# Two small TensorE products per head: stationary operand of 12 columns in place of 128

**Profiler page.** One profiled execution on the slowest core, in us unless ns is written; L12 is line 12 of the kernel. 1 busy time (PEld: TensorE's weight loads), 2 busy tenths in 40 slices (PEclk: granted clock), 3 DMA queues, 4 the chain that ended last, 5 costly groups with the idle time before them and its releaser, 6 DMA issues.

```text
span 767.8 us, 11624 instructions
## 1 busy us (share of the span) xinstructions
PE 732.5 (95%) x3920; PEld 681.7 (89%) x3920; DVE 390.0 (51%) x617; ACT 395.1 (51%) x748; POOL 368.8 (48%) x294
## 2 busy tenths in 40 slices
PE   4699999979999989999999999999999999999997
PEld 3499988969898878999998899899999998999996
DVE  4677999868898854422224333332322214333333
ACT  1278888868898884322235444442322225444442
POOL 5177989878898995222123223231331222322330
PEclk9999999999999999999999999999999999999999
DMA  6756364562516300421122211214311122121112
GB/s 131 173 127 154 78 143 101 118 151 64 129 29 142 93 1 0 124 62 33 44 71 68 82 55 55 85 52 147 100 45 38 42 69 83 55 72 65 55 42 82
DMA packets 81515, 62.56 MB, mean 81 GB/s; under 512 B 28992, under 2 KB 72768, under 8 KB 81472
## 3 DMA queue, kind: packets, MB, share of 16 engines
q1 hardware_dynamic: 81472, 62.02, 30.9%
HBM read 38.81 MB, written 3.15 MB: 55 GB/s over the span
## 4 chain that ended last, share of the span: by engine, by line
PE 55%; issue 2%; POOL 1%; ACT 1%; DVE 1%; DMA 0%; DVEq 0%; POOLq 0%; ACTq 0%
PE banks L680 13%; PE banks L681 13%; PE banks L682 13%; PE banks L1042 5%; PE banks L1043 5%; PE banks L1045 5%; POOL wl L871 1%; DVE g_sb L973 0%; DVE gl L976 0%; DMA out_dram<-out_sb 0%; ACT neg L925 0%; ACT gh L927 0%; ACT wh L903 0%; ACT neg L923 0%; DVE out_sb L984 0%
## 5 line engine op out<-in xcount | busy, mean ns | idle before, releaser
L871 POOL TENSOR_TENSOR wl<-raw,wh 128x1024 fp32r<-128x1024 f32 (+3 forms) x50 | 126.4, 2528 | 317.8 <-ACT wh L903 317.8
L333 POOL TENSOR_TENSOR p_lo<-probs,p_hi 128x384 fp32r<-128x384 f32 x192 | 198.6, 1056 | 56.6 <-ACT p_hi L381 55.2
L380 ACT ACTIVATE probs<-banks 128x384 f32<-128x384 f32 x192 | 95.0, 495 | 42.0 <-PE banks L610 38.3
L482 DVE TENSOR_REDUCE half_max<-banks 128x1 f32<-128x384 f32 x192 | 98.9, 544 | 24.9 <-PE banks L597 23.3
L680 PE MATMUL banks<-xh,wh 128*128 128x384 f32 x288 | 96.4, 335 | 0.8 <-POOL wl L871 0.5
L682 PE MATMUL banks<-xh,wl 128*128 128x384 f32 x288 | 96.2, 334 | 0.0
L681 PE MATMUL banks<-xl,wh 128*128 128x384 f32 x288 | 96.2, 334 | 0.0
L967 DVE TENSOR_SCALAR g_sb<-banks 128x384 f32<-128x384 f32 x64 | 35.5, 557 | 116.6 <-ACT neg L923 116.6
L381 ACT ACTIVATE p_hi<-banks 128x384 fp32r<-128x384 f32 x192 | 94.4, 492 | 0.0
L680 PE MATMUL banks<-yh,wh 128*128 128x384 f32 x256 | 86.0, 336 | 0.0
L682 PE MATMUL banks<-yh,wl 128*128 128x384 f32 x256 | 85.9, 336 | 0.0
(11 more groups left out here) (115 smaller groups left out, 1500.8 us busy)
## 6 DMA issues: line engine op xcount, KB each, us to landing
operands<-wh SPq DMA_DIRECT2D x36, 384.0 KB, 6.8
raw<-in_moe_w SPq DMA_DIRECT2D x36, 256.0 KB, 3.8
raw<-in_moe_w_in SPq DMA_DIRECT2D x32, 256.0 KB, 2.8
raw<-in_moe_w_out SPq DMA_DIRECT2D x32, 256.0 KB, 2.9
wl<-wh SPq DMA_DIRECT2D x12, 384.0 KB, 5.9
q_raw<-in_q SPq DMA_DIRECT2D x16, 192.0 KB, 3.5
k_raw<-in_k SPq DMA_DIRECT2D x16, 192.0 KB, 3.8
v_raw<-in_v SPq DMA_DIRECT2D x16, 192.0 KB, 2.4
```

What stands on the lines that cost most here:

```text
L333: pool.tensor_tensor(p_lo[:, at, :], probs[:, step % RING, :], p_hi[:, at, :].bitcast(FP32), ALU.subtract).then_inc(pl_done, 1)
L380: act.activation(probs[:, step % RING, :], scores, ACT.Exp, scale=SCALE)
L482: dve.tensor_reduce(half_max[:, m % 2, n // 2, n % 2:n % 2 + 1], mx_ps[n % 2][:, 0:HALF], AX.X, ALU.max).then_inc(mx_read, 1)
L871: pool.tensor_tensor(wl[:, j, 0:cols], raw[:, j, 0:cols], wh[:, j, 0:cols].bitcast(FP32), ALU.subtract).then_inc(w_ready, 1)
```

**Old kernel.**

| what | value |
|---|---|
| median of 3 runs | 769.16 us (766.87 to 769.96) |
| the profiled execution: its time, its span | 769.96 us, 767.8 us |
| TensorE matmul busy, share of the span | 732.5 us, 95% |
| VectorE, ScalarE, GpSimd busy | 51%, 51%, 48% |
| TensorE busy between 100 and 150 us / between 200 and 250 us | 49.22 us / 48.95 us |
| VectorE busy in the same two stretches | 44.55 us / 44.81 us |
| granted TensorE clock, 150 to 200 us / 250 to 290 us / other stretches | 0.97 / 0.96 / 1.00 |
| mean weight load of 128x128 for L625, of 128x64 for L626 | 190 ns, 135 ns |
| L655 in the whole trace | 16 matmuls, median 270 ns |
| L660 in the whole trace | 32 records for 16 products, median 275 ns |
| longest wait of L655 for VectorE's `row_max` | 0.9 us, once |
| VectorE waiting for L660 | 8.4 us in 3 waits |

**Task.**

```python
q_bucket = sum((q @ proj > 0) * powers)          # 6 bits
k_bucket = sum((k @ proj > 0) * powers)
scores = where(q_bucket[:, None] == k_bucket[None, :], q @ k.T / 8, -1e9)
attn = exp(scores - max(scores, axis=-1))
attn = attn / (sum(attn, axis=-1) + 1e-9)
x = attn @ v                                      # per head, heads joined to 1536 x 512
h = maximum(maximum(x @ w1, x @ w2), x @ w3)      # 512 -> 768
x = h @ w_out                                     # 768 -> 512
h = x @ w_in                                      # 512 -> 2048
out = where(h > 0, h, exp(minimum(h, 0)) - 1) @ w_out2
```

**Change tried.** The zero padding goes. `ones` becomes 128 x 12 and `row_max` 128 x 24 (two buffers of 12), and the transpose and the sum are issued with these narrow operands and write 12 partitions of PSUM instead of 128. `total` and `empty` are allocated with 14 partitions instead of 128; the matmul that uses them (L633) is written as before and so now has 14 rows instead of 128. VectorE's set-up loses the zeroing of `row_max`, and the constants of `total` are written in another order with one memset less in the chain.

```diff
-        ones = sb("ones", [P, P])
+        ones = sb("ones", [P, ROWS])
...
-        total = sb("total", [P, 2, 2 * D], FP32R)
-        empty = sb("empty", [P, 2, S], FP32R)
+        total = sb("total", [ROWS + 2, 2, 2 * D], FP32R)
+        empty = sb("empty", [ROWS + 2, 2, S], FP32R)
...
-        row_max = sb("row_max", [P, 2, P])
+        row_max = sb("row_max", [P, 2, 2, T])
...
-        mt_all = mx_ps[0][:, HALF:HALF + P]
-        mt_ps = mt_all[0:ROWS, :]
-        sum_all = mx_ps[1][:, HALF:HALF + D]
-        sum_ps = sum_all[0:ROWS, :]
+        mt_ps = mx_ps[0][0:ROWS, HALF:HALF + P]
+        sum_ps = mx_ps[1][0:ROWS, HALF:HALF + D]
...
-                dve.memset(row_max[:], 0.0).then_inc(rows_set, 1)
-                dve.memset(total[:].bitcast(FP32), 0.0).then_inc(rows_set, 1)
+                dve.memset(total[:, :, 0:D].bitcast(FP32), 0.0).then_inc(rows_set, 1)
+                dve.memset(total[:, :, D:2 * D].bitcast(FP32), EPS_LO).then_inc(rows_set, 1)
...
-                        pe.transpose(mt_all, row_max[:, (s.off + 1) % 2, :], ident[:]).then_inc(mt_ready, 1)
+                        pe.transpose(mt_ps, row_max[:, (s.off + 1) % 2, :, :].rearrange("p a t -> p (a t)"),
+                                     ident[:]).then_inc(mt_ready, 1)
...
-                        pe.matmul(sum_all, ones[:], val_sum[:], start=True, stop=True).then_inc(sum_ready, 1)
+                        pe.matmul(sum_ps, ones[:], val_sum[:], start=True, stop=True).then_inc(sum_ready, 1)
```

More of the change, by code:

```diff
@@ L428, in set_totals @@
                 dve.memset(minus[:], -1.0).then_inc(rows_set, 1)
-                dve.memset(row_max[:], 0.0).then_inc(rows_set, 1)
-                dve.memset(total[:].bitcast(FP32), 0.0).then_inc(rows_set, 1)
+                dve.memset(total[:, :, 0:D].bitcast(FP32), 0.0).then_inc(rows_set, 1)
+                dve.memset(total[:, :, D:2 * D].bitcast(FP32), EPS_LO).then_inc(rows_set, 1)
                 dve.wait_ge(rows_set, 19)
                 dve.memset(minus[0:T, :], 0.0).then_inc(rows_set, 1)
-                dve.memset(total[0:ROWS + 2, :, D:2 * D].bitcast(FP32), EPS_LO).then_inc(rows_set, 1)
+                dve.memset(total[0:ROWS + 1, :, D:2 * D].bitcast(FP32), EPS_HI).then_inc(rows_set, 1)
                 dve.wait_ge(rows_set, 21)
-                dve.memset(total[0:ROWS + 1, :, D:2 * D].bitcast(FP32), EPS_HI).then_inc(rows_set, 1)
+                dve.memset(total[0:ROWS, :, D:2 * D].bitcast(FP32), 0.0).then_inc(rows_set, 1)
                 dve.wait_ge(rows_set, 22)
-                dve.memset(total[0:ROWS, :, D:2 * D].bitcast(FP32), 0.0).then_inc(rows_set, 1)
-                dve.wait_ge(rows_set, 23)
                 dve.memset(total[0:T, :, D:2 * D].bitcast(FP32), float(S)).then_inc(rows_set, 1)
@@ L485, in emit @@
                     dve.wait_ge(mx_read, s.count(STEPS, 2 * STEPS))
-                    dve.tensor_reduce(row_max[:, m % 2, 0:ROWS].rearrange("p (a t) -> p a t", a=2),
+                    dve.tensor_reduce(row_max[:, m % 2, :, :],
                                       half_max[:, m % 2, :, :].unsqueeze(1).to_broadcast([P, 2, T, 2]), AX.X, ALU.max
@@ L497, in emit @@
                         dve.wait_ge(consts, 14)
-                        dve.wait_ge(rows_set, 24)
+                        dve.wait_ge(rows_set, 23)
                     rows = operands[m % GROUP][96:96 + ROWS, Q1, :]
```

**Estimate beforehand.** TensorE was taken to bound attention, the first 290 us. Saving 0.10 us in each of 16 slots, 1.6 us, gave 769.2 - 1.6, about 767.6 us; the prediction was 767.8 us, range 764.5 to 772.5 us.

**Effect.** New time over old: 1.012, so slower.

The changed kernel took 777.66 us (median of 4 runs, 777.1 to 780.05) against 769.21 us (median of 4) for the kernel before: ratio 1.012, 95% interval 1.0097 to 1.0144. It is 8.45 us slower, where 767.8 us in a range of 764.5 to 772.5 us was forecast.

A forecast was written before the change was run, and what follows sets the result against it.

The forecast's parts named there:

- That TensorE sets the pace and what happens in line there counts: Attention, first 290 us: TensorE, busy 49.22 of 50 us from 100 to 150 us, sets the pace.
- up to its full length: Attention: what TensorE saves in line is worth at most its whole duration in kernel time.
- L633 has the same moving columns with fewer rows, so I expect no change in it: Closing product of each head half in attention: fewer rows, same moving columns, no change in time expected.
- The estimate of 0.10 us saved per slot by the narrow transpose and the narrow sum: Attention slots, two small products costing 0.34 us: 0.10 us saved per slot, 1.6 us over 16 slots.
- 0.23 us of the step for mostly exposed loading: Transpose and sum in a slot: 0.34 us cost, 0.11 us streaming, remaining 0.23 us mostly exposed weight loading.
- The evidence for it, that the 64-column product with the low part of v (L626) runs with no gap: Attention: 64-column load takes 135 ns against 190 ns for 128, no gap, so changing width costs nothing visible.
- The set-up is worth nothing: Set-up: VectorE saves the 0.27 us memset and some more, but then waits 1.01 us for L597 anyway.
- The named way to a slower time, the clock: Attention: low-clock stretches lengthen, about 3 us, perhaps 5 us more, for 774 us; slower by over 0.5%: chance 0.15.

**Why the prediction was wrong.**

The main cause: two kinds of matmul, the closing product with 14 of 128 rows and the sum of the values with 12 of 128 columns, differ in form from their neighbours, and at each change of form TensorE starts the next weight load only with its own matmul and no longer behind the one that is running (for the closing product 0.30 us of idle time before the load, where there was none). In this kernel nearly all other loads are hidden, and TensorE sets the pace of attention, so the exposed loads are paid for. With the closing product (`total` times `empty`, L633, which ends each of the 32 head halves) cut from 128 to 14 rows and nothing else changed, the kernel took 773.14 us against 768.37 us (+0.66%). With only the transpose and the sum cut from 128 to 12 columns it took 770.98 us against 768.37 us (+0.5%). The whole change gave +1.2% (777.66 against 769.21 us), so the two parts account for it. In a slot, which is one head's turn in the attention pipeline, they add 0.37 and 0.19 us by themselves and 0.57 us together.

1. **That TensorE sets the pace and what happens in line there counts: right for the most part.** Two slots in a row, from transpose to transpose, grew from 16.54 and 15.05 us (from 194.4 us on) to 17.11 and 15.63 us (from 200.2 us on), with the clock granted in full. But "up to its full length" was too simple. Of 12.5 us that the 14-row product adds in line (0.39 us in 32 places), only 4.8 us show. One of the two products of a slot is followed by a wait for ScalarE to empty the bank that the next half needs, and that matmul came 0.57 us behind its neighbour before and 0.18 us with the 14-row product. So about half of the cost fell into slack. The added time at the transpose and the sum has no such wait behind it and showed in full (0.19 us a slot).

2. **"L633 has the same moving columns with fewer rows, so I expect no change in it": this is the step that failed.** The forecast put the 14 rows of the closing product at nothing; by themselves they cost 4.8 us, the larger part of the slowdown. It is true that the product itself is no dearer: issued twice in a row with 14 rows, the second added 0.17 us, as any matmul of 384 columns here. But the first starts 0.27 us behind its neighbour instead of 0.18, the next full-width one 0.37 us behind it instead of 0.18, and the one after 0.28 us later, because at both changes, to 14 rows and back, the load of 128 columns starts only with its own matmul. The number of rows used was taken for a matter of storage, and it decides whether the load is hidden. With 64 rows the distances are the same 0.27, 0.37 and 0.28 us, so it is not the smallness that costs. The Trainium skill, TensorEngine Tiling (Array Packing), Key Properties, says that changing the tiling mode, not just the tile, drains TensorE, and its Available Configurations list 64 and 32 rows as modes of their own. The traces agree: 14 and 64 rows pay, and the 96-row product of the maxima, for which the page lists no mode of its own, follows at 0.17 to 0.18 us.

3. **The estimate of 0.10 us saved per slot by the narrow transpose and the narrow sum: wrong in sign.** The narrow loads are indeed shorter (a load of `ones` took a median of 90 ns instead of 191 ns), but what counts is when they start. The forecast took 0.23 us of the step for mostly exposed loading that a narrow operand would shorten. But the load for the sum was hidden before: in the slot at 211 us it started 0.11 us ahead of its matmul, as the transpose started. With 12 columns, in the slot at 217.5 us, it starts with its own matmul. The stretch from the transpose to the second matmul behind went from 0.51 to 0.70 us. Cutting the sum alone to 12 columns gave 0.69 us, so the sum does all of it: the narrow transpose started 0.18 us behind the matmul ahead of it, with no gap, and saved nothing either.

4. **The evidence for it, that the 64-column product with the low part of v (L626) runs with no gap, was read too widely.** That product is fp32r and has 384 moving columns, the sum is plain fp32 and has 64. When the fp32 sum was given the same 64 columns, its stretch was 0.74 us against 0.51 us. So the fp32r product with 64 columns and the fp32 transpose with 12 keep their loads hidden, and the plain fp32 sum with 12 or 64 columns does not. Whether it is the type that makes the difference is not shown, since no run changed it alone. The Trainium skill, PSUM — Partial Sum Buffer, The four PSUM rules, mentions that float32r matmuls force the column mask of the whole array. That would explain why L626 is exempt, and TensorEngine Tiling (Array Packing), Restrictions (under Tile-to-Partition Mapping), says that column tiling excludes transposing fp32, which would explain the transpose; no run here shows the masks themselves.

5. **The set-up is worth nothing: right, as far as one execution of each tells.** It was said that the 0.27 us memset that falls away is followed by a wait of 1.01 us for TensorE. The first closing product, behind the set-up, starts at 51.13 us before and at 51.18 us after.

6. **The named way to a slower time, the clock: not what happened.** It was said that longer stretches at a lower clock could bring 774 us. The granted clock from 150 to 200 us is 0.97 in both kernels, and 1.00 from 200 to 250 us, where each slot is 0.57 us longer all the same. The second short stretch at the lower level did not grow either; it moved, from 0.83 between 280 and 290 us to 0.83 between 300 and 310 us. From the last closing product of the loop's first pass to the next one, a stretch that holds the waits at the end of the pass, it is 14.6 us before and 14.5 us after. (The 1.00 of the table for the other stretches does not hold for the set-up: near 34 us matmuls of 384 columns start 0.32 us apart in both kernels, nearly twice the 0.17 us, which is the lower of the clock's two levels.)

What stays open: what exempts the 64-column fp32r product, and why a 12-column fp32 transpose keeps its load hidden where a 12-column fp32 sum does not.

**What to carry to other kernels.**

Where TensorE is the bottleneck and its weight loads are hidden, keep every matmul in the form of its neighbours: pad a small stationary operand with zeros rather than cut it, or put narrow products of the same form next to each other so that the change of form is paid for once (two 14-row products in a row took only 0.17 us more than one). A narrower operand makes the load shorter, but a load in full behind a running matmul costs nothing, and a short exposed one does. Before adding up what such gaps cost, look at what the next matmuls wait for: a gap just ahead of a wait for another engine costs nothing as long as it is no longer than the wait. What paid here were 14 and 64 rows, and 12 and 64 columns of one plain fp32 product; other sizes and types are for a trace to show.

**What the runs showed of the hardware.**

- A change between 128 rows and 14 or 64 rows cost (0.92 - 0.53) = 0.39 us for the way in and out together, for products of 384 columns with stationary operands 128 columns wide at the full clock. A product with 96 rows starts 0.17 to 0.18 us behind its full-width neighbours, and they behind it: no change of form.
- For the plain fp32 sum (64 moving columns), 12 and 64 columns of the stationary operand are both a change of form: 0.70 and 0.74 us for a stretch of 0.51 us. An fp32r product with 64 columns (384 moving) and an fp32 transpose with 12 are none: both start 0.17 to 0.18 us behind a matmul of 384 columns.
- Between two products in the same reduced form a load is hidden as usual: the second of two 14-row products was loaded 0.17 us ahead of its start.
- The busy share hides the time: it rose from 95% to 96% while the kernel got slower, because the records beside an exposed load are longer (0.44 us for 0.34 us) and count as busy. The starts, and "issue" idle time before weight loads, show it.
